# Merged and reordered transfers in a chunked delta-rule attention, with the query loads issued by ScalarE

## The diff under test

- Keys, values, beta and the inverse images move in half as many transfers of twice the size: a half of the partitions now holds two neighbouring batches, and TT and TN lie in one tensor and one image.
- In SyncE's order the store of the Gram matrix comes ahead of the value load, the key load ahead of the load of the images, and the gate weights are loaded in turn -3 and not in turn 0.
- The clearing of the tail of expert_out, one transfer of 3456 KB in turn 3, becomes one of 128 rows in each turn from 0 on.
- Query loads from chunk 2 on are issued by ScalarE, behind its copies of the turned queries of chunk c+2.
- On TensorE the logits of chunk c-1 come between the state and the scores of chunk c.

```diff
+        def load_q(eng, c):
+            for half in range(2):
+                for bp in range(BP):
+                    eng.dma_start(qin[c % 2][rows(half), :, bp, 0:D],
+                                 q[BP * half + bp, :, c * C:(c + 1) * C, :].rearrange("h s d -> s h d")).then_inc(q_in[c % 2], 16)
...
             def load(src, dst, c, done):
-                for bp in range(BP):
-                    for half in range(2):
-                        sp.dma_start(dst(bp, rows(half)),
-                                     src[2 * bp + half, :, c * C:(c + 1) * C, :].rearrange("h s d -> s h d")).then_inc(done, 16)
+                for half in range(2):
+                    sp.dma_start(dst[rows(half), :, 0:D],
+                                 src[BP * half:BP * half + BP, :, c * C:(c + 1) * C, :].rearrange("b h s d -> s (b h) d")
+                                 ).then_inc(done, 16)
...
+            def inverse_in(x):
                 for half in range(2):
-                    sp.dma_start(dst[rows(half), :, :].rearrange("p u t -> p (u t)"), img[:, U * C * half:U * C * (half + 1)]
-                                 ).then_inc(done, 16)
+                    sp.dma_start(inv[x % 2][rows(half), :, :, :].rearrange("p m u t -> p m (u t)"),
+                                 img_i.rearrange("t (m a n) -> a t m n", m=2, a=2)[half]).then_inc(t_in[x % 2], 16)
...
             for c in range(FIRST, NCH):
+                x, y = c + 3, c + 2
+                if there(x):
+                    sp.wait_ge(kk_ready, BP * (x + 1))
+                    wait(sp, diag_in[(x - 1) % 2], 16 * NBK * ((x + 1) // 2))
+                    gram_out(x)
                 if c >= 0 and there(c + 2):
                     sp.wait_ge(vp_ready, BP * (c + 1))
                     load_v(c + 2)
-                if there(c + 3):
-                    x = c + 3
-                    sp.wait_ge(kk_ready, BP * (x + 1))
-                    wait(sp, diag_in[(x - 1) % 2], 16 * NBK * ((x + 1) // 2))
-                    store_image(img_k, KK[x % 3], kk_out)
+                if there(x):
                     sp.wait_ge(kk_out, 32 * (x + 1))
                     wait(sp, solved, x - 1)
-                    for blk in range(NBK):
-                        sp.dma_start(Ain[x % 2][solver_rows(blk), :, :], diagonal(img_k, blk)).then_inc(diag_in[x % 2], 16)
...
+                    gram_blocks_in(x)
+                if x == 0:
...
+                    load_q(sp, 1)
+                    load_v(1)
+                    for j in range(JD):
+                        sp.dma_start(rt["wgn"][:, j, 0:E], w_gate[j * P:(j + 1) * P, :]).then_inc(gate_in, 16)
+                        sp.dma_start(rt["wgn"][:, j, E:2 * E], w_noise[j * P:(j + 1) * P, :]).then_inc(gate_in, 16)
+                if there(y):
+                    sp.wait_ge(solved, y + 1)
+                    if y == 0:
                         sp.wait_ge(image_zeroed, 64)
...
+                    inverse_out(y)
                 if there(c + 6) and c + 6 >= 2:
                     sp.wait_ge(kn_ready, c + 5)
                     load_k(c + 6)
-                if there(c + 4) and c + 4 >= 2:
-                    sp.wait_ge(qT_mm, HG * (c + 3))
-                    load_q(c + 4)
-                if c == 3:
-                    sp.wait_ge(zero_made, 2)
-                    sp.dma_start(ys[TAIL[0]:TAIL[1], :].rearrange("(r p) d -> p r d", p=P),
-                                 zero[:, :].unsqueeze(1).to_broadcast([P, (TAIL[1] - TAIL[0]) // P, DM])).then_inc(tail_cleared, 16)
+                if there(y):
+                    if c >= 0:
+                        sp.wait_ge(x0_mm, BP * (c + 1))
+                    sp.wait_ge(t_out, 16 * 2 * NBK * (y + 1))
+                    inverse_in(y)
...
+                if c >= 0:
+                    for n in range(TAILS):
+                        at = TAIL[0] + P * (TAILS * c + n)
+                        if at < TAIL[1]:
+                            sp.wait_ge(zero_made, 2)
+                            sp.dma_start(ys[at:at + P, :], zero[:, :]).then_inc(tail_cleared, 16)
...
@@ ScalarE, behind the copies of qT
+                if there(c + 4) and c + 4 >= 2:
+                    act.wait_ge(qT_mm, HG * (c + 3))
+                    load_q(act, c + 4)
                 if there(c + 1):
                     act.wait_ge(g32_mm, c + 2)
                     nc.scalar.mul(G32[:, :, :].rearrange("p u t -> p (u t)"), banks[TB][:, :], -1.0).then_inc(g32_ready, 1)
...
@@ TensorE
                     if c + 1 < NCH:
                         state(c)
+                    if c >= 1:
+                        logits(c - 1)
                     scores_u(c)
-                if c >= 1:
-                    logits(c - 1)
```

More of the change, by code:

```diff
@@ L113, in slots_of, with attention @@
     return nc.vector.tensor_copy(dst[:, lo:hi], r["slotf"][:, lo:hi])
-def attention(nc, q, k, v, beta, w_gate, w_noise, noise, img_k, img_t, img_n, xs, ys, xall, ident, rt, region_rows):
+def attention(nc, q, k, v, beta, w_gate, w_noise, noise, img_k, img_i, xs, ys, xall, ident, rt, region_rows):
     B, H, S, D = q.shape
@@ L143, in attention @@
         XB, YB, TB, GB = (0, 2, 4, 6)
-        kin = [sb(f"kin{i}", [P, BP, H, D]) for i in range(2)]
-        vin = [sb(f"vin{i}", [P, BP, H, D]) for i in range(2)]
+        kin = [sb(f"kin{i}", [P, U, D]) for i in range(2)]
+        vin = [sb(f"vin{i}", [P, U, D]) for i in range(2)]
         qin = [sb(f"qin{i}", [P, H, BP, C]) for i in range(2)]
@@ L151, in attention @@
         PT = [sb(f"PT{i}", [P, U, C]) for i in range(2)]
-        TT = [sb(f"TT{i}", [P, U, C]) for i in range(2)]
-        TN = [sb(f"TN{i}", [P, U, C]) for i in range(2)]
+        inv = [sb(f"inv{i}", [P, 2, U, C]) for i in range(2)]
+        TT = [t[:, 0, :, :] for t in inv]
+        TN = [t[:, 1, :, :] for t in inv]
         G16 = sb("G16", [P, U, C // 2])
@@ L177, in attention @@
         TAIL = (2 * N, ys.shape[0])
+        TAILS = -(-(TAIL[1] - TAIL[0]) // (P * NCH))
         gx = sb("gx", [P, BP, DM])
@@ L275, in load_k @@
             def load_k(c):
-                load(k, lambda bp, part: kin[c % 2][part, bp, :, :], c, k_in[c % 2])
+                load(k, kin[c % 2], c, k_in[c % 2])
             def load_v(c):
[L279 to L285, removed]
+                load(v, vin[c % 2], c, v_in[c % 2])
@@ L287, in solver_rows, with diagonal, gram_out @@
+            def diagonal(img, m, blk):
+                pitch = img.shape[1]
+                return bass.AP(img.tensor, 2 * U * C * m + blk * (BK * pitch + BK), [[C, 2 * U], [pitch, BK], [1, BK]])
             def solver_rows(blk):
                 return slice(2 * U * blk, 2 * U * blk + 2 * U)
-            def store_image(img, src, done):
+            def gram_out(x):
                 for half in range(2):
-                    sp.dma_start(img[:, U * C * half:U * C * (half + 1)], src[rows(half), :, :].rearrange("p u t -> p (u t)")
-                                 ).then_inc(done, 16)
@@ L295, in load_image, with gram_blocks_in, inverse_out @@
-            def load_image(dst, img, done):
+                    sp.dma_start(img_k[:, U * C * half:U * C * (half + 1)],
+                                 KK[x % 3][rows(half), :, :].rearrange("p u t -> p (u t)")).then_inc(kk_out, 16)
+            def gram_blocks_in(x):
+                for blk in range(NBK):
+                    sp.dma_start(Ain[x % 2][solver_rows(blk), :, :], diagonal(img_k, 0, blk)).then_inc(diag_in[x % 2], 16)
+            def inverse_out(x):
+                for blk in range(NBK):
+                    sp.dma_start(diagonal(img_i, 0, blk), fs[x % 2][solver_rows(blk), :, :]).then_inc(t_out, 16)
+                    sp.dma_start(diagonal(img_i, 1, blk), fsn[x % 2][solver_rows(blk), :, :]).then_inc(t_out, 16)
@@ L302, in _ @@
             sp.wait_ge(made, 8)
-            load_q(0)
+            load_q(sp, 0)
             load_v(0)
             for c in range(FIRST, NCH):
+                x, y = c + 3, c + 2
[3 more added lines that the diff above has]
+                    gram_out(x)
                 if c >= 0 and there(c + 2):
@@ L309, in _ @@
                     load_v(c + 2)
-                if there(c + 3):
-                    x = c + 3
-                    sp.wait_ge(kk_ready, BP * (x + 1))
-                    wait(sp, diag_in[(x - 1) % 2], 16 * NBK * ((x + 1) // 2))
-                    store_image(img_k, KK[x % 3], kk_out)
+                if there(x):
                     sp.wait_ge(kk_out, 32 * (x + 1))
                     wait(sp, solved, x - 1)
-                    for blk in range(NBK):
-                        sp.dma_start(Ain[x % 2][solver_rows(blk), :, :], diagonal(img_k, blk)).then_inc(diag_in[x % 2], 16)
[L319 to L328, removed]
-                        sp.wait_ge(image_zeroed, 64)
[L330 to L338, removed]
+                    gram_blocks_in(x)
@@ new lines, in _ @@
+                if x == 0:
+                    sp.wait_ge(zero_made, 1)
```

(58 more changed lines are left out.)

## The program it belongs to

```python
def _attn_ref(q, k, v, beta):
    k_n = k / (np.linalg.norm(k, axis=-1, keepdims=True) + 1e-06)
    state = np.zeros((B, H, D, D))
    for t in range(S):
        kt, vt, bt = k_n[:, :, t], v[:, :, t], beta[:, :, t, None]
        y[:, :, t] = np.einsum('bhd,bhde->bhe', q[:, :, t], state)
        v_old = np.einsum('bhde,bhd->bhe', state, kt)
        state = state + bt[:, :, :, None] * np.einsum('bhd,bhe->bhde', kt, vt - v_old)
    return y

def _moe_ref(x, w_gate, w_noise, noise, w1, w2):
    noisy = x @ w_gate + np.log1p(np.exp(x @ w_noise)) * noise
    # the best two experts of each token, softmax of their two logits as weights
    # out[token] += weight * (relu(x[token] @ w1[e]) @ w2[e])

def _moe2_ref(x, w_in, w_out):
    h = x @ w_in
    return (h * np.clip(h + 3.0, 0.0, 6.0) / 6.0) @ w_out
```

## Baseline

| what | us |
|---|---|
| time, median of 3 runs | 1440.91 (1434.23 to 1442.82) |
| profiled execution | 1446.7 |
| span of its trace | 1445.0 |
| PE busy | 1304.3 (90%) |
| DVE busy | 462.8 (32%) |
| ACT busy | 372.7 (26%) |
| POOL busy | 447.8 (31%) |

### One profiled run, no edit

One profiled execution on the slowest core, in us unless ns is written; L12 is line 12 of the kernel. 1 busy time (PEld: TensorE's weight loads), 2 busy tenths in 40 slices (PEclk: granted clock), 3 DMA queues, 4 the chain that ended last, 5 costly groups with the idle time before them and its releaser, 6 DMA issues. The chain is left out here.

```text
span 1445.0 us, 33985 instructions
## 1 busy us (share of the span) xinstructions
PE 1304.3 (90%) x14560; PEld 1239.8 (86%) x14561; DVE 462.8 (32%) x1033; ACT 372.7 (26%) x750; POOL 447.8 (31%) x574
## 2 busy tenths in 40 slices
PE   4887989999950999999999999996799999999998
PEld 3787988889950899999989999996698989898987
DVE  3231322323325222222222222222534344443432
ACT  3221222321212222222222222223223233333332
POOL 6543223332625634333333724241410101010000
PEclk9787887977775899999999999998799999999999
DMA  6666675564426333131313133131201111110000
GB/s 130 112 122 107 121 188 101 114 104 79 168 92 226 115 131 131 44 131 44 131 44 131 47 127 131 44 131 46 85 27 39 34 33 33 33 33 22 7 16 22
DMA packets 201204, 125.49 MB, mean 87 GB/s; under 512 B 161344, under 2 KB 185136, under 8 KB 200720
## 3 DMA queue, kind: packets, MB, share of 16 engines
q1 hardware_dynamic: 187968, 76.70, 22.7%
q0 software_dynamic: 13136, 47.30, 9.6%
HBM read 81.22 MB, written 42.73 MB: 86 GB/s over the span
## 5 line engine op out<-in xcount | busy, mean ns | idle before, releaser
L1215 DVE SCALAR_TENSOR_TENSOR hlo<-mbank,hhi 128x256 fp32r<-128x256 f32 x232 | 98.6, 425 | 354.6 <-ACT hhi L1168 354.6
L1168 ACT ACTIVATE hhi<-mbank 128x256 fp32r<-128x256 f32 x232 | 88.9, 383 | 369.0 <-PE mbank L1254 369.0
L1104 POOL TENSOR_TENSOR whi<-raw,unit 128x6144 fp32r<-128x6144 f32 x8 | 83.4, 10423 | 279.7 <-PE mbank L1267 266.9
L1267 PE MATMUL mbank<-whi,hhi 128*128 128x384 f32 x464 | 162.1, 349 | 0.0
L1267 PE MATMUL mbank<-wlo,hhi 128*128 128x384 f32 x464 | 158.0, 341 | 0.0
L1267 PE MATMUL mbank<-whi,hlo 128*128 128x384 f32 x464 | 157.6, 340 | 0.0
L1449 DVE SCALAR_TENSOR_TENSOR xall<-xall,mbank 128x512 f32<-128x512 f32 x96 | 66.1, 689 | 237.5 <-ACT xall L1385 237.5
L1347 POOL DMA_INDIRECT xall<-expert_out,slots x48 | 48.1, 1003 | 288.6 <-DVE xall L1408 227.6
L1385 ACT ACTIVATE xall<-mbank,three 128x512 f32<-128x512 f32 x96 | 66.0, 688 | 269.3 <-PE mbank L1484 269.3
L1498 PE MATMUL mbank<-whi,ghi 128*128 128x384 f32 x384 | 131.4, 342 | 0.1
L1498 PE MATMUL mbank<-wlo,ghi 128*128 128x384 f32 x384 | 129.9, 338 | 0.0
(11 more groups left out here) (221 smaller groups left out, 2192.0 us busy)
## 6 DMA issues: line engine op xcount, KB each, us to landing
raw<-in_moe_w POOLq DMA_DIRECT2D x14, 1536.0 KB, 9.8
xin<-expert_in SPq DMA_DIRECT2D x30, 384.0 KB, 3.2
expert_out<-yb SPq DMA_DIRECT2D x29, 384.0 KB, 2.5
gram_image<-KK SPq DMA_DIRECT2D x24, 256.0 KB, 3.4
TT<-inverse_image SPq DMA_DIRECT2D x24, 256.0 KB, 4.1
TN<-inverse_image_n SPq DMA_DIRECT2D x24, 256.0 KB, 5.2
kin<-in_k SPq DMA_DIRECT2D x48, 96.0 KB, 4.1
qin<-in_q SPq DMA_DIRECT2D x48, 96.0 KB, 3.6
```

The lines of the kernel that those rows point to most:

```text
L1104: nc.gpsimd.tensor_tensor(whi[par][:, :], raw[:, :], unit[:, 0:1].to_broadcast([P, WC]), ALU.mult).then_inc(hi_split, 1)
L1168: nc.scalar.activation(hhi[:, f, :], bank[b][:, 0:TE], ACT.Relu).then_inc(hhi_done[b], 1)
L1215: nc.vector.scalar_tensor_tensor(out=hlo[:, f, :], in0=bank[b][:, 0:TE], scalar=0.0, in1=hhi[:, f, :].bitcast(F32), op0=ALU.max, op1=ALU.s ...
L1267: last = nc.tensor.matmul(bank[6 + r][:, 0:DM], h[:, f, r * P:(r + 1) * P], w[par][:, WH + f * DM:WH + (f + 1) * DM], start=(f == 0 and n ...
```

## Forecast, written ahead of the run

TensorE was taken to set the pace in the first 400 us. Three ended waits, 21 us, and steadier feeding with the shorter start, 7 us, were to give 1413 us, between 1380 and 1443 us.

## Measured

The edit cost 0.68% of the run time.

| kernel | median, us | range, us | runs |
|---|---|---|---|
| before | 1433.07 | 1423.95 to 1445.25 | 20 |
| changed | 1446.22 | 1433.02 to 1456.97 | 20 |

The ratio to the kernel before is 1.0068, 95% interval [1.0037, 1.0099]: slower, by two thirds of a per cent. The profiled execution of the changed kernel took 1446.59 us, its span is 1444.5 us; that of the kernel before, at 1446.7 us, lay above all its 20 timed runs, so a second trace of it was taken later (1439.14 us, span 1437.4 us).

What follows compares the result with a forecast made beforehand.

Steps and rivals of the forecast that it cites:

- a shorter start: Start of the kernel: counted together with steadier feeding as 7 us of gain.
- Three waits of TensorE: First 400 us: ending waits for gate weights, inverse image and tail clearing gains 8.6 + 4.7 + 7.8 = 21 us.
- The largest: TensorE's wait ended by the gate weights: loading them two stages earlier gains 8.6 us.
- The second: TensorE's wait ended by the inverse image: taking loads and instructions out of SyncE's queue gains 4.7 us.
- The third: Stretch with the tail cleared in one piece: 914 matmuls against 1136 in the best stretch, 7.8 us lost.
- Steadier feeding: Later stretch of the first 400 us, slowed with almost no idle time: about one 6.2 us loss returns, 7 us with shorter start.
- TensorE does set the pace of the loop: First 400 us: TensorE sets the pace, losing time by waits and by work at the lower clock after them.
- ScalarE's issuing fits: Between ScalarE's copies of turned queries and of G: four query loads take 5.1 us, within 6.83 us of idle time.
- the way to a slower kernel: ScalarE's issue takes 10.49 us, G comes 3.7 us late in some ten chunks: 37 us, 1457 us; over 1% slower: 0.13.

## Afterwards

### Why the prediction was wrong

It forecast 1413 us, faster by 28 us from 1441; the changed kernel took 1446.22 us against 1433.07 us in the same series, slower by 0.7%.

**The main cause of the loss is the early place of the gate weight loads.** With these six small loads moved behind the start, and nothing else, the changed kernel took 1439.63 us, ratio 1.0006 [0.9964, 1.0048] to the kernel before, where it had 1.0068 [1.0037, 1.0099]; with the query loads of the start back in their old place as well, 1439.42 us, ratio 1.0000 [0.9962, 1.0038]. The first two intervals overlap a little, so how much came back is known only roughly. In their early place they stand in SyncE's queue ahead of the third chunk's key load and hold it for 5.8 us (33.30 to 39.08 us), while the query loads that ScalarE now issues run beside them. The first merging on TensorE, the joining of the inverted blocks with which the loop gets going, starts at 62.96 us; the kernel before has 58.29 and 55.08 us in two traces. The prediction saw that the weights came two stages earlier and counted only the wait that this ends, not what they stand in front of; it even counted on a shorter start.

How they cost the time isn't shown. By the traces, one of each kernel, the late start can't be all of it: with the query loads back on SyncE the first merging came at 60.49 us and the loss stayed (ratio 1.0058 [1.0019, 1.0097]), with the weights moved it came at 60.46 us and the loss was gone. The same early place in the kernel before, and nothing else, made its first merging start at 59.87 us but gave 0.998 [0.9945, 1.0014]. So as far as these ratios tell, the early weights cost only together with the rest of the change, and why is open. The tail cleared in pieces may have a part in it: with the clearing put back in one piece and the weights left early, the ratio was 0.9969 [0.9916, 1.0023], but over six of twelve executions; the median of all twelve, 1444.82 us, lies 0.5% above the kernel before.

**Three waits of TensorE were counted as 21 us of gain, and the gain did not come.** That was the step that failed. The largest, 8.6 us for the gate weights, was removed alone from the kernel before: 1436.64 us, ratio 0.9997 [0.9965, 1.0029], so it was worth at most 5 us (0.35%). The turn of the loop that held it, 38.20 us long with 29.43 us of work, became 36.04 us with 33.47 us of work on as many matmuls, at a granted clock of 0.67 instead of 0.77 (0.87 in a second trace). Idle time and slow time changed places. The second, 4.7 us for the inverse image, was in part the scatter of one trace: a second trace of the same kernel has 1.6 us, and six traces with the merged transfers have 1.1 to 3.5 us. The third, 7.8 us laid to the clearing of the tail, came from comparing one stretch with the best one, which in the second trace issued 1013 matmuls and not 1136; nothing shows that clearing the tail at once cost so much. The stop of 2.60 us seen beside it ended 1.4 us after a block of code had landed, as all such stops do (last section).

**Steadier feeding, counted with 7 us, did not arrive; TensorE stands longer in the loop.** In ten traces of kernels with all their loads, its waits for nothing that the profile names, the stops, add up to 12.1 to 19.2 us with the old transfers (four traces) and to 21.0 to 36.6 us with the merged and reordered ones (six). Neither putting the query loads back on SyncE (31.7 us), nor the gate weights later (30.2 us), nor the tail in one piece (25.4 us), nor the logits behind the scores (21.0 us) brought them back to the old level. What is left is the merged loads, SyncE's new order, or several changes together; which was not tried. Without the key, value and query loads from chunk 2 on they fell from 30.2 to 18.5 us. Longer stops are not shown to cost time: the longest, 36.6 us, stand in the trace of the changed kernel with its start as before, whose ratio is 1.0000. There the granted clock of the loop (57 to 405 us) was 0.87, against 0.81 and 0.84 in the two traces of the kernel before. So here too more idle time went with a higher clock.

**What was right.** TensorE does set the pace of the loop: it was busy for 319.15 of the 348.00 us from 57 to 405 us in the kernel before, and for 321.95 us in the changed one. ScalarE's issuing fits: four loads took 4.29 us in a gap of 8.94 us, the factor G waited for TensorE as before, and the way to a slower kernel that the prediction named, G coming late, never occurred. With the query loads back on SyncE the time was 1447.49 us. The Trainium skill, "DMA: Bandwidth & Descriptors", section "Issuing engines are not separate DMA queues", says that issuing from several engines saves only the sequencer's time to issue; this pair of runs agrees. SyncE did get time back: its waits for the Gram matrix, 0 to 450 us, grew from 18.8 to 102.9 us. But 75.8 us of them stand with the query loads back on SyncE as well, so most of it comes from the rest of the change, and none of it shortened the kernel.

### What to carry to other kernels

Before a transfer is moved forward to end a wait, look at what stands behind it in its new place: here, with six small loads at the start of the pipeline, the transfers behind them went out 3.4 to 5.5 us later, and taking the six from there ended the loss. Where the granted clock rises and falls as it does here, an idle gap is no measure of what removing it gains: remove it alone and time that. Compare a window with the same window in a second trace, not with the best stretch of its own; two traces of the same kernel here differed by 3 us in the start and by 2 us in the loop.

### What the runs showed of the hardware

The stops of TensorE without a named cause are, by their timing, waits for its code. Each trace's records of the instruction queue (q8) show 82 blocks of 16 KB, in the loop one about every 5 us on average. In all eleven traces every stop of over 1 us ends 1.2 to 1.8 us after such a block landed. One of them in the changed kernel, by the timeline:

```profile
167.02 1.55 PE L736 MATMUL bank<-kT 64*64 64x64 f32 x51
171.30 0.45 PE L736 MATMUL bank<-kT 64*64 64x64 f32 x8 [2.73 <-issue]
```

and what the DMA queues moved in the 4.57 us ahead of the stop, and in the stop (packets, MB, share of 16 engines):

```profile
DMA packets 432, 1.09 MB, mean 238 GB/s; under 512 B 50, under 2 KB 236, under 8 KB 432
...
q1 hardware_dynamic: 432, 1.09, 96.5%
```

```profile
DMA packets 85, 0.12 MB, mean 45 GB/s; under 512 B 14, under 2 KB 84, under 8 KB 84
...
q1 hardware_dynamic: 84, 0.11, 10.7%
q8 instruction: 1, 0.02, 2.3%
```

SyncE had issued the inverse image and two pieces of the tail just before; while data moved at 238 GB/s no block came, and the next one (q8) moved when it was nearly through. The other traces bear this out. In the 4 us before a block that such a stop waited for, packets took 97% of the 16 DMA engines' time on average over the eleven traces; before the loop's other blocks, 53%. That such bursts hold the blocks back is read from this, not shown by an experiment of its own. The Trainium skill, "Runtime: NRT & Kernel Launch", section "Instruction fetch mechanics", says that code streams in blocks of 16 KiB and that crossing a block is mostly hidden. The block size agrees with the trace. Most crossings are hidden here too, but not all: in the loop of the changed kernel 10 of 65 blocks were followed by a stop of over 1 us, and in the eleven traces all stops add up to 12.1 to 36.6 us of some 330 us.

Within one kernel the time follows the mean granted clock: over the 177 executions compared, of ten kernels, 0.01 more clock went with 7 us less.
